# Value products in chunks of 256 queries, with scores of the tile four ahead in front of each product

**Profiler page.** How to read it: one execution, slowest core, us unless ns; L and a number is a source line. 1 busy time by engine, 2 the same in 40 slices (tenths; PEclk the granted TensorE clock), 3 DMA queues, 4 the chain that set the end, 5 groups by cost and what they waited for, 6 DMA issues and landing times.

```text
span 701.7 us, 10787 instructions
## 1 busy us (share of the span) xinstructions
PE 679.3 (97%) x3646; PEld 525.3 (75%) x3646; DVE 370.4 (53%) x661; ACT 300.3 (43%) x580; POOL 240.8 (34%) x236
## 2 busy tenths in 40 slices
PE   7999999999999999999999999999999999999995
PEld 3667676667767678888888888888885788888884
DVE  5856566567665656567535645544396611333110
ACT  5757577566776732223311233122254322443221
POOL 4887455637560570044007201700001212121111
PEclk9999999999999999999999999999999999999998
DMA  9913124042100430003001100010155531011011
GB/s 264 308 48 113 52 63 114 1 113 69 46 23 12 133 120 0 1 1 120 1 1 60 60 0 0 0 61 1 61 178 166 207 140 60 31 32 46 31 60 50
DMA packets 22224, 49.94 MB, mean 71 GB/s; under 512 B 3288, under 2 KB 5720, under 8 KB 22168
## 3 DMA queue, kind: packets, MB, share of 16 engines
q1 hardware_dynamic: 19184, 41.07, 18.7%
q0 software_dynamic: 2480, 7.87, 3.4%
q10 hardware_dynamic: 504, 0.29, 0.1%
HBM read 42.92 MB, written 6.55 MB: 71 GB/s over the span
## 4 chain that ended last, share of the span: by engine, by line
PE 88%; DVE 4%; ACT 3%; issue 2%; DMA 1%; POOL 0%; ACTq 0%; POOLq 0%; DVEq 0%
PE ps L1646 9%; PE ps L1589 8%; PE ps L1632 7%; PE ps L1749 6%; PE ps L1787 6%; PE ps L1751 6%; PE ps L1789 6%; PE ps L1750 6%; PE ps L1788 6%; PE ps L1847 3%; PE ps L1849 3%; PE ps L1848 3%; PE ps L1882 3%; PE ps L1880 3%; PE ps L1881 3%
## 5 line engine op out<-in xcount | busy, mean ns | idle before, releaser
L1102 DVE TENSOR_REDUCE neg_max<-ps 128x1 f32<-128x768 f32 x96 | 91.0, 948 | 17.1 <-PE ps L1589 17.1
L871 ACT ACTIVATE relu<-ps 128x512 f32<-128x512 f32 x48 | 28.7, 598 | 166.3 <-PE ps L1751 166.3
L805 ACT ACTIVATE probs<-ps,neg_max 128x768 f32<-128x768 f32 x96 | 87.0, 911 | 3.9 <-DVE neg_max L1102 3.9
L1632 PE MATMUL ps<-cst,probs 128*128 128x128 f32 x576 | 84.0, 276 | 2.9 <-DVE pt L1115 1.3
L817 ACT ACTIVATE pt<-ps 128x384 f32<-128x384 f32 x144 | 66.5, 495 | 37.0 <-PE ps L1632 36.1
L1632 PEld LDWEIGHTS ps<-cst,probs 128*128 128x128 f32 x576 | 65.0, 141 | 14.4 <-DVE pt L1115 6.3
L1749 PE MATMUL ps<-xt_hi,wi_hi 128*128 128x512 f32 x192 | 75.7, 394 | 0.0
L1787 PE MATMUL ps<-wo_hi,g_hi 128*128 128x512 f32 x192 | 74.8, 390 | 0.0
L1751 PE MATMUL ps<-xt_hi,wi_lo 128*128 128x512 f32 x192 | 74.8, 389 | 0.0
L1789 PE MATMUL ps<-wo_hi,g_lo 128*128 128x512 f32 x192 | 74.7, 389 | 0.0
L1750 PE MATMUL ps<-xt_lo,wi_hi 128*128 128x512 f32 x192 | 74.7, 389 | 0.0
(11 more groups left out here) (204 smaller groups left out, 1314.7 us busy)
## 6 DMA issues: line engine op xcount, KB each, us to landing
w_raw<-w SPq DMA_DIRECT2D x16, 512.0 KB, 6.5
raw_q<-qT SPq DMA_DIRECT2D x30, 192.0 KB, 4.4
raw_k<-kT SPq DMA_DIRECT2D x29, 192.0 KB, 4.0
wi_raw<-w_in SPq DMA_DIRECT2D x4, 1024.0 KB, 5.1
wo_raw<-w_out SPq DMA_DIRECT2D x4, 1024.0 KB, 5.3
pair_raw<-kT SPq DMA_DIRECT2D x8, 384.0 KB, 7.1
pair_raw<-qT SPq DMA_DIRECT2D x8, 384.0 KB, 6.5
v_sb<-v SPq DMA_DIRECT2D x16, 192.0 KB, 2.5
```

The source lines that it names most:

```text
L805: nc.scalar.activation(probs[s][:, :], score_bank(s), ACT.Exp, bias=neg_max[:, s:s + 1], accum_out=row_sum[:, c, r, 0:1]).then_inc(exp_don ...
L1102: nc.vector.tensor_reduce(neg_max[:, s:s + 1], score_bank(s), AX, ALU.max, negate=True).then_inc(max_done, 1)
L1632: last_mm = nc.tensor.transpose(unit(tt, h, first, i < EARLY, i - 1 < EARLY)[:, P * u:P * u + P], probs[tt % BUFFERS][:, P * kt:P * kt + P ...
```

**Starting point.**

| | us | share of the span |
|---|---|---|
| median of 3 runs | 703.95 | |
| the profiled execution, its own time | 703.51 | |
| its span in the profile | 701.7 | |
| TensorE matmul busy | 679.3 | 97% |
| TensorE weight load busy | 525.3 | 75% |
| VectorE busy | 370.4 | 53% |
| ScalarE busy | 300.3 | 43% |
| GpSimd busy | 240.8 | 34% |

**Computes.**

```python
def _attn_ref(q, k, v, proj):
    B, H, S, D = q.shape
    scale = 1.0 / np.sqrt(D)
    n_bits = proj.shape[1]
    q_bits = (np.einsum('bhsd,dk->bhsk', q, proj) > 0).astype(np.int64)
    k_bits = (np.einsum('bhsd,dk->bhsk', k, proj) > 0).astype(np.int64)
    ...
    mask = q_bucket[:, :, :, None] == k_bucket[:, :, None, :]
    scores = scale * np.matmul(q, k.transpose(0, 1, 3, 2))
    scores = np.where(mask, scores, -1000000000.0)
    scores = scores - np.max(scores, axis=-1, keepdims=True)
    attn = np.exp(scores)
    attn = attn / (np.sum(attn, axis=-1, keepdims=True) + 1e-09)
    return np.matmul(attn, v).astype(np.float32)

x = attn_out.transpose(0, 2, 1, 3).reshape(B * S, H * D)
x = _moe_ref(x=x, **moe_kwargs)          # relu(x @ w_in), squared, scaled, @ w_out
return _moe2_ref(x=x, **moe2_kwargs)     # one of 8 experts a token, by a gate
```

**Change tried.** A chunk is 2 query tiles (256 queries) instead of 3, so a pair has three bursts instead of two. From the third pair on they follow tiles 5, 9 and 13 (that is tile 1 of the next pair); in the first two pairs they follow tiles 9, 11 and 13. In the tile with a burst, the scores of the tile four ahead are issued behind the tile's transposes and before the burst, and the next tile has none in front of its transposes. ScalarE copies the product out directly behind the exponential of the tile two after the burst, before it copies the units of the tile one after it; before, it first took another exponential and then copied the product and the units of two tiles. The inverse of a chunk is turned in one part of 2 blocks instead of two parts of 2 and 1. The tiles with mask and hash pieces are moved, and the tiles whose second unit VectorE copies are those whose index plus 3 isn't a mask tile (6 of 12, as before). The buffers of product and inverse alternate over the chunks of all pairs.

```diff
-CHUNK_TILES = 3
+CHUNK_TILES = 2
...
-PIECE_AT = {(0, 7): (1, 0), (0, 10): (1, 1), (0, 11): (1, 2), (1, 0): (1, 3), (1, 1): (1, 4), (2, 0): (1, 5),
-            (2, 1): (2, 0), (3, 0): (2, 1), (3, 11): (2, 2), (4, 0): (2, 3), (4, 11): (2, 4), (5, 0): (2, 5)}
-MASK_TILES = (2, 3, 5, 6, 8, 9)
+PIECE_AT = {(0, 9): (1, 0), (0, 10): (1, 1), (0, 11): (1, 2), (1, 9): (1, 3), (1, 10): (1, 4), (1, 11): (1, 5),
+            (2, 9): (2, 0), (2, 11): (2, 1), (3, 8): (2, 2), (3, 11): (2, 3), (4, 8): (2, 4), (4, 11): (2, 5)}
+FIRST_MASK_TILES = (2, 3, 4, 5, 7, 8)
+SECOND_MASK_TILES = (0, 1, 3, 5, 7, 8)
+MASK_TILES = (0, 1, 3, 4, 5, 7)
 MASK_UNITS = len(MASK_TILES)
-BACK_PARTS = ((0, 2), (2, 3))
-BACKS = CHUNKS_PER_PAIR * len(BACK_PARTS)
+DVE_TILES = tuple(t for t in range(TILES_PER_PAIR) if (t + 3) % TILES_PER_PAIR not in MASK_TILES)
 EARLY = 2
 
 
-def back_tiles(prev_early):
-
-    return (4, 7, 10, 11) if prev_early else (1, 4, 7, 10)
-
-
-def value_step(c, early):
-
-    if c == 0:
-        return 10 if early else 7
-    return 2 if early else 1
-
-
-def acts_behind(tt, first, early, prev_early):
-
-    last = TILES_PER_PAIR
-    bursts = [(value_step(0, early), 0, 0)]
-    if not first:
-        bursts += [(value_step(1, prev_early), 1, 1), (value_step(0, prev_early) - last, 0, 1)]
-    for step, c, back in bursts:
-        if tt == step + 2:
-            return None, ()
-        if tt == step + 3:
-            return (c, back), (step + 1, step + 2)
-    return None, () if first and tt == 0 else (tt - 1,)
+def value_step(i, c):
+
+    return TILES_PER_PAIR * i + (9 + 2 * c if i < EARLY else 5 + 4 * c)
+
+
+VALUE_STEPS = {value_step(i, c): (i, c) for i in range(PAIRS) for c in range(CHUNKS_PER_PAIR)}
+BACK_STEPS = {step + 5: chunk for step, chunk in VALUE_STEPS.items()}
+
+
+def values_before(i, tt):
+
+    return sum(step < TILES_PER_PAIR * i + tt for step in VALUE_STEPS)
+
+
+def mask_piece(i, tt):
+
+    tiles = FIRST_MASK_TILES if i == 0 else SECOND_MASK_TILES if i <= EARLY else MASK_TILES
+    return tiles.index(tt) if tt in tiles and i < PAIRS - 1 else None
...
-    z, c = divmod(group, 2) if first else (group % 2, group // 2)
+    z, c = divmod(group, CHUNKS_PER_PAIR) if first else (group % 2, group // 2)
     return c, z, CHUNK_TILES * c + j
 
 
 def last_tile(c, first):
 
-    return 8 + CHUNK_TILES * c if first else TILES_PER_CHUNK * (c + 1) - 1
+    return TILES_PER_PAIR // 2 + CHUNK_TILES * (c + 1) - 1 if first else TILES_PER_CHUNK * (c + 1) - 1
...
-        oT = [sb(f"oT{c}", [P, CHUNK], F32) for c in range(2)]
+        oT = [sb(f"oT{n}", [P, CHUNK], F32) for n in range(2)]
...
-        inv_wide = [sb(f"inv_wide{c}", [P, CHUNK_TILES, 2, HD], F32) for c in range(CHUNKS_PER_PAIR)]
+        inv_wide = [sb(f"inv_wide{n}", [P, CHUNK_TILES, 2, HD], F32) for n in range(2)]
...
-        def value_bank(c):
-            return ps[:, 6 + c, 0:CHUNK]
+        def value_bank(i, c):
+            return ps[:, 6 + (CHUNKS_PER_PAIR * i + c) % 2, 0:CHUNK]
...
-        def unit(tt, h, first, early, prev_early):
-
-            done = 0 if first else 1 + (tt > value_step(1, prev_early))
-            done += tt > value_step(0, early)
-            return ps[:, 6 + (h + done) % 2, 0:HALF]
+        def unit(i, tt, h):
+
+            return ps[:, 6 + (h + values_before(i, tt)) % 2, 0:HALF]
...
-            def keep_units(i, tt, first, early, prev_early):
-
-                c, z, j = head_tile(tt, early)
-                if j % CHUNK_TILES == 0 and z == 0 and not first:
-
-                    act.wait_ge(pv_done, i * CHUNKS_PER_PAIR + (c - 1))
+            def keep_units(i, tt):
+
+                c, z, j = head_tile(tt, i < EARLY)
+                if j % CHUNK_TILES == 0 and z == 0 and i > 0:
+
+                    act.wait_ge(pv_done, (i - 1) * CHUNKS_PER_PAIR + (c + 1))
                 q = P * (j % CHUNK_TILES)
-                for h in range(2 if tt in MASK_TILES else 1):
+                for h in range(1 if tt in DVE_TILES else 2):
                     act.wait_ge(units_done, tile_unit(i, tt, h) + 1)
                     nc.scalar.activation(pt[c][z][:, 3 * h:3 * h + 3, q:q + P],
-                                         unit(tt, h, first, early, prev_early).rearrange("p (k q) -> p k q", k=3),
+                                         unit(i, tt, h).rearrange("p (k q) -> p k q", k=3),
                                          ACT.Copy).then_inc(units_kept, 1)
 
-            def keep_oT(i, c, first):
-                act.wait_ge(pv_done, i * CHUNKS_PER_PAIR + (c + 1))
-                if not first:
-
-                    act.wait_ge(x_done, i * BACKS + (2 * c - 2))
-                nc.scalar.activation(oT[c][:, :], value_bank(c), ACT.Copy).then_inc(oT_done, 1)
+            def keep_oT(i, c):
+                n = i * CHUNKS_PER_PAIR + c
+                act.wait_ge(pv_done, n + 1)
+                if n >= 2:
+
+                    act.wait_ge(x_done, n - 1)
+                nc.scalar.activation(oT[n % 2][:, :], value_bank(i, c), ACT.Copy).then_inc(oT_done, 1)
...
-            def pair(i, first, early, prev_early, earlier, last):
+            def pair(i, last):
                 for tt in range(TILES_PER_PAIR):
-                    exp(i, tt, first, early)
-                    result, tiles = acts_behind(tt, first, early, prev_early)
-                    if result:
-                        c, back = result
-                        keep_oT(i - back, c, first or (earlier and back == 1))
-                    for t in tiles:
-                        if t >= 0:
-                            keep_units(i, t, first, early, prev_early)
-                        else:
-                            keep_units(i - 1, TILES_PER_PAIR + t, earlier, prev_early, prev_early and not earlier)
+                    exp(i, tt)
+                    step = TILES_PER_PAIR * i + tt
+                    if step - 2 in VALUE_STEPS:
+                        keep_oT(*VALUE_STEPS[step - 2])
+                    if step > 0:
+                        keep_units(*divmod(step - 1, TILES_PER_PAIR))
...
-                if tt in back_tiles(prev_early) and not first:
-                    c, part = divmod(back_tiles(prev_early).index(tt), 2)
-                    lo, hi = BACK_PARTS[part]
-                    v_.wait_ge(oT_done, (i - 1) * CHUNKS_PER_PAIR + (c + 1))
-                    keep_x(i - 1, c, lo, hi, beside(s, P * (hi - lo)))
+                if TILES_PER_PAIR * i + tt in BACK_STEPS:
+                    keep_x(*BACK_STEPS[TILES_PER_PAIR * i + tt], beside(s, CHUNK))
...
-            def keep_x(i, c, lo, hi, inv):
-
+            def keep_x(i, c, inv):
+
+                n = i * CHUNKS_PER_PAIR + c
+                v_.wait_ge(oT_done, n + 1)
                 b, k = divmod(i, BATCH_PAIRS)
                 first_tok = SEQ * b + CHUNK * c
-                nc.vector.tensor_tensor(x_cols[:, k, first_tok + P * lo:first_tok + P * hi], inv,
-                                        oT[c][:, P * lo:P * hi], ALU.mult).then_inc(x_done, 1)
+                nc.vector.tensor_tensor(x_cols[:, k, first_tok:first_tok + CHUNK], inv, oT[n % 2][:, :],
+                                        ALU.mult).then_inc(x_done, 1)
...
+                    if step + 1 in VALUE_STEPS:
+                        add_eps(*VALUE_STEPS[step + 1])
+                    if step in VALUE_STEPS:
+                        invert(*VALUE_STEPS[step])
+                    if step - 1 in VALUE_STEPS:
+                        widen_inv(*VALUE_STEPS[step - 1])
...
-            def turn_inv(i, c, lo, hi, dst):
-
-                pe.wait_ge(inv_widened, i * CHUNKS_PER_PAIR + (c + 1))
-                for j in range(lo, hi):
-                    last_mm = nc.tensor.transpose(dst[:, P * (j - lo):P * (j - lo) + P],
-                                                  inv_wide[c][:, j, :, :].rearrange("p z d -> p (z d)"), ident)
+            def turn_inv(i, c, dst):
+
+                n = i * CHUNKS_PER_PAIR + c
+                pe.wait_ge(inv_widened, n + 1)
+                for j in range(CHUNK_TILES):
+                    last_mm = nc.tensor.transpose(dst[:, P * j:P * j + P],
+                                                  inv_wide[n % 2][:, j, :, :].rearrange("p z d -> p (z d)"), ident)
...
-                product = value_before(i, tt)
+                product = VALUE_STEPS.get(TILES_PER_PAIR * i + tt - 1)
                 if product and h == 1:
                     pe.wait_ge(oT_done, product[0] * CHUNKS_PER_PAIR + (product[1] + 1))
                 elif tt > 0:
                     unit_kept(i, tt - 1, 1 if product else h)
                 elif not first:
-                    unit_kept(i - 1, TILES_PER_PAIR - 1, h)
+                    unit_kept(i - 1, TILES_PER_PAIR - 1, 1 if product else h)
                 for u in range(3):
                     kt = 3 * h + u
-                    last_mm = nc.tensor.transpose(unit(tt, h, first, i < EARLY, i - 1 < EARLY)[:, P * u:P * u + P],
...
+            def next_scores(i, tt):
+
```

(88 more changed lines are left out.)

59 lines of the change are left out of this document (20 added, 39 removed).

**After the run.** Slower: a run takes 0.9% more time than it did.

The change made the kernel slower. It takes 710.04 us (median of 9 runs, 708.25 to 713.89) against 703.95 us for the kernel before (9 runs, 702.88 to 707.56); the ratio is 1.009, with a 95% interval of 1.0057 to 1.0124. The forecast was 699.5 us, between 694 and 705.5.

The account below looks back on a forecast made before the run. TensorE was taken to bound the eight head pairs up to about 255 us, though not quite full. Terms -13.5 + 7 + 2 = -4.5 us gave 699.5 us, range 694 to 705.5 us.

Parts of the forecast that it names:

- the sum's list of what the change adds: Around the value bursts: two additions, 7 us of TensorE standing still and 2 us for eight more bursts.
- the stall behind the bursts: Behind each burst TensorE waits for ScalarE's copy of the value bank: 0.3 us, 24 times, 7 us.
- the fill of eight more bursts: Eight more bursts fill and drain: near 1.5 us, with slightly dearer short matmuls 2 us.
- the waits between bursts: TensorE's waits for VectorE copies before transposes and exponentials before scores fall to about a third, removing 5.5 us.
- the wait in front of the bursts: TensorE's 8.2 us wait for ScalarE copies ahead of value bursts nearly vanishes, removing about 8 us.
- The strongest way to the other side: ScalarE falls behind between bursts: exponential waits stay whole, stalls 0.7 us, 708 us; slower by over 0.5% had chance 0.12.

Follow-up runs that it names:

- second series of the changed kernel: The changed kernel run once more, unedited, beside the kernel before: 710.54 us, ratio 1.0058.
- late masks and even share: Changed kernel, one mask buffer, second pair's masks staged from tile 3 on, VectorE copying second units of even tiles: 700.93 us, ratio 0.9944.

**Why the prediction was wrong.**

The forecast was 699.5 us, 4.5 us faster; the kernel became 6.1 us slower.

**Main cause: one early wait, on nothing that the forecast had looked at.** While a pair runs, TensorE makes the masks of the next pair in six pieces, VectorE puts them into one staging buffer, and GpSimd reads them out of it. The change also moved the tables that say beside which tile a piece is made: in the second pair the first piece went from tile 2 to tile 0. VectorE then reaches the single staging buffer at 34.4 us, while GpSimd reads the first pair's masks out of it only until 42.1 us, since it has 64x768 splits of 1.8 us to do first. VectorE waits 7.9 us, the row maxima and exponentials stop, and TensorE idles 3.8 us. After that the granted clock of TensorE is 0.53 over 6.8 us, that is, nearly all the time the lower of its two levels (1.2 of 2.4 GHz), so that a value burst takes 5.07 us instead of 2.81. With a second staging buffer and nothing else changed, the kernel took 703.41 us instead of 710.04, and the burst at 95.27 us came at 88.65: 6.6 us, all of it ahead of the third pair's first burst. With the buffer left single and the pieces moved to tile 3 and later, it took 703.89 us. In the profiled execution one half of this is idleness, 3.8 us, and the other half is the clock, 1.82 us for scores and mask piece and 5.00 for the burst where 1.03 and 2.74 were usual, 3.05 us. The idleness comes alone as well: in a second series of the changed kernel the three executions of 12 with a mean clock of 0.997 or more took 707.02 us in the middle, 3.5 us more than the kernel before at such a clock (703.49). The Trainium skill (TensorE: Matmul & The Clock Gate, Part 1: The HAM clock gate) says that the array's clock is gated to half after idleness and given back once the engine has been busy again; the trace agrees: 0.94 in the idle stretch, 0.53 behind it, 1.00 from 51.5 us on.

**The step that failed first** is the sum's list of what the change adds. It had two things, the stall behind the bursts, where TensorE waits for ScalarE to copy the value product out, and the fill of eight more bursts. Of the 10.5 us between the forecast and the result this omission is 6.6 (710.04 - 703.41); the other 3.9 come from the waits between bursts, told below, which were 6.8 us worse than forecast while the other terms were 2.4 us better. The moved tables were in the diff, but were read as shuffling of equal work. What they moved was the time at which one engine first needs a buffer that another must empty, and that engine, GpSimd, was busy 6.04 of the 7 us from 34 us on.

**Right: the wait in front of the bursts,** where TensorE waited for ScalarE's copies of the probabilities. It was to vanish nearly and did, 8.9 to 0.9 us; without the scores in front, with chunks of 256, it was 17.5 us and the kernel took 710.95 us.

**Right, a little dear: the stall behind the bursts.** 0.3 us 24 times was forecast, 0.24 us 23 times came, 5.6 us in all. The copy of 256 columns took 0.38 us, as worked out. The eight bursts more cost 24 x 2.74 - 16 x 4.02 = 1.4 us, forecast as 2.

**Wrong: that the waits between bursts would fall to a third.** They were to lose 5.5 us. The waits for VectorE's copies did fall, from 6.3 to 3.7 us with two staging buffers, but those for exponentials rose from 4.5 to 8.4. So with the early event taken out, the sum was -8.4 - 2.6 + 3.9 + 5.6 + 1.4 = -0.1 us instead of -4.5, and the measured ratio of 0.9986 is even; a pair takes 28.93 us against 28.95. That shorter distances between bursts leave less to catch up was an argument without a row. It left out that the bursts are also shorter (2.74 us against 4.02), while ScalarE and VectorE have about the same work in all; that this is why the waits stayed is likely, but not shown.

**Why the exponentials are late** is settled in part only. That ScalarE has one exponential instead of two in each burst is a small part at most: with the old order restored the waits for exponentials fell only from 8.4 to 7.6 us. The median stayed at 703.5 us, and among executions with a clock of 0.996 or more the kernel was 2.0 us faster (701.40 against 703.39), mostly in the last pair. That the copies are shared unevenly matters: with VectorE copying the second unit of every other tile it took 700.56 us, 2.9 us less than with two buffers alone. But the listed waits hardly moved with it (18.2 to 18.0 us), so by which wait it gains is shown only for the last 40 us or so of the attention, where TensorE waited 2.7 us less for VectorE's copies and 1.0 us more for ScalarE's; and the same even share on chunks of 384 gained nothing (704.96 us beside 705.54, at an equal clock 1.1 us slower).

**The strongest way to the other side** was told as ScalarE falling behind between bursts, for 708 us. Its own terms give more: waits for exponentials that stay whole are 2.4 us and stalls of 0.7 instead of 0.3 us are 9.6, which on top of 699.5 makes 711.5. That the measured 710.04 us lies near either figure is chance. The waits for exponentials did stay and even grew, but without the early event they led to an even result; the stalls behind the bursts were 0.24 us and never reached 0.7.

**Which part is worth keeping.** With chunks of 384 the scores in front alone gave 702.35 us beside 704.06, and the same scores split, half in front of and half behind the burst, 699.44 us beside 704.22, 4.8 us faster, which is about what was forecast for the whole change. Chunks of 256 alone, with two staging buffers, cost 7 us.

**What to carry to other kernels.**

When a change moves the step in which an engine writes a shared buffer, write down when the other engine has emptied it, at the earliest use and not in the steady state; the first round has the least room, and one buffer more, or two steps later, is worth trying before the change is judged. An engine that stands in front of a wait on both sides of a piece of work can be helped twice by cutting filler work in two: half of the scores covered the wait ahead of the burst and half the one behind it, where all in front only traded one for the other. And an idle time of TensorE of some 3.8 us cost up to 6.85 us here, since half clock followed it in most executions. Where an edit is worth 1 or 2 us, compare executions of equal granted clock: by the medians the old order of ScalarE gained nothing, at an equal clock 2 us.

**What the runs showed of the hardware.**

The loss behind the idle time is real work at half speed, 3.05 us behind 3.8 us of idleness. It seems not to come every time: in the second series of the changed kernel (12 executions) three had a mean granted clock of 0.997 or more and took 706.87 to 707.25 us, others 0.995 with 708.18 and 709.13 us. None of the three was profiled, so that they had the idle time without the half clock is an inference from their times and mean clocks.

The clock also fell where TensorE wasn't idle. In the profiled execution of the changed kernel, in the routing of the last stage, TensorE was busy 10.00 of 10 us, with many thin matmuls of 8 columns:

```profile
530.00:540.00 10.00, 10.00 (x60) 8.19 (x59) 6.03 (x13) 4.38 (x8) 0.00 (x0) 0.79 0.72 237
540.00:550.00 10.00, 9.75 (x50) 4.73 (x49) 6.62 (x28) 5.63 (x8) 0.00 (x0) 0.87 0.21 81
```

In the kernel before it was 1.00 in both windows of the profiled execution, with the same routing from 523 us on. Clock lost is 10 x 0.21 + 10 x 0.13 = 3.4 us; with 3.8 us of idleness and 3.05 us of the early half clock that is the whole of the 10.1 us by which the two spans differ. Three other profiled executions show such a drop between 520 and 550 us: the changed kernel's second one, that with two buffers (0.70 from 530 to 540 us), and that with late masks and even share. Executions with a mean clock of 0.993 or less and 2.5 to 6.5 us more are found in every kernel run here, the kernel before among them (10 of 29 in one series, 14 of 28 in another), so it is no part of what the change costs. What decides it was not tried.
